# Token rows of r and k loaded apart from v, another order on GpSimd, three weight splits moved to VectorE

### Which function is being tuned?

```python
for t in range(S):
    kt, vt, rt = (k[:, :, t], v[:, :, t], r[:, :, t])
    cur = np.einsum('bhd,bhe->bhde', u[None] * kt, vt)
    y[:, :, t] = np.einsum('bhd,bhde->bhe', rt, state + cur)
    state = w[None, :, :, None] * state + np.einsum('bhd,bhe->bhde', kt, vt)
...
h = x @ w_in;  g = np.maximum(h, 0) + alpha * np.minimum(h, 0);  x = g @ w_out       # first layer
h = x @ w_in2; g = h * np.tanh(softplus(h));                     out = g @ w_out2    # second layer
```

### What was edited?

The token rows of r and k get a transfer and semaphores of their own, one chunk ahead, that wait for the products and `k_state` of the chunk that had the buffer; v's transfer alone waits for the attention products. GpSimd's order within a chunk changes. The first three low parts of the weights go from GpSimd (one in each of chunks 1 to 3) to VectorE (after units 16, 17 and 18), and weights 3 to 5, whose raw buffers those free, are loaded later.

```diff
-        pool_slots = (0, 1, 2, 6, 10, 14, *range(STEPS, 2 * STEPS - len(last_slots)))
+        pool_slots = (6, 10, 14, *range(STEPS, 2 * STEPS - len(last_slots)))
...
-            def load_tokens(c):
+            def load_rk(c):
+
+                reached(sp, s_rk, c - 1)
+                reached(sp, kstate_done, c - 1)
+                sp.dma_start(rkv_tok[:, c % 2, 0:2], rkv[c, :, 0:2]).then_inc(rk_in[c % 2], 16)
+
+            def load_v(c):
 
                 reached(sp, av_done, PAIRS * (c - 1))
-                reached(sp, s_rk, c - 1)
-                sp.dma_start(rkv_tok[:, c % 2], rkv[c]).then_inc(tok_in[c % 2], 16)
+                sp.dma_start(rkv_tok[:, c % 2, 2], rkv[c, :, 2]).then_inc(v_in[c % 2], 16)
...
+            load_rk(2)
             for c in range(2, CHUNKS_PER_TILE + 1):
+                load_rk(c + 1)
                 load_rows(c)
-                load_tokens(c)
+                load_v(c)
                 fill_holes(sp, c - 2)
-                load_weights(c + 1)
-
-            c = CHUNKS_PER_TILE + 1
-            load_rows(c)
-            fill_holes(sp, c - 2, (0,))
-            load_tokens(c)
-            weights_after = {6: range(6, 10), 7: range(10, 14), 8: range(14, 16)}
-            for c in range(6, CHUNKS):
+
+            weights_after = {5: range(3, 6), 6: range(6, 10), 7: range(10, 14), 8: range(14, 16)}
+            for c in range(CHUNKS_PER_TILE + 1, CHUNKS):
+                if c + 1 < CHUNKS:
+                    load_rk(c + 1)
                 load_rows(c)
-                fill_holes(sp, c - 2)
-                load_tokens(c)
+                fill_holes(sp, c - 2, (0,) if c == CHUNKS_PER_TILE + 1 else (0, 1))
+                load_v(c)
                 for i in weights_after.get(c, ()):
                     load_weights(i)
...
             def keys_of(c, par, x):
 
                 reached(pool, score_done, 4 * c + 2 * x - 2)
+                if isinstance(c, int) and c == CHUNKS_PER_TILE + 1:
+                    pool.wait_ge(key_done, 2 * c)
...
@@ gpsimd, first_tile @@
                     queries_of(c, par, 0)
                     scale_for_state(c, par, uses)
+                    queries_of(c, par, 1)
                     rows_for_state(c, par, 0)
-                    queries_of(c, par, 1)
+                    products(c + 1, 1 - par, (c + 1) // 2 + 1)
                     rows_for_state(c, par, 1)
-                    products(c + 1, 1 - par, (c + 1) // 2 + 1)
-                    if c < CHUNKS_PER_TILE:
-                        split_lo(c - 1)
...
@@ gpsimd, chunk @@
                 keys_of(c, par, 0)
                 queries_of(c, par, 0)
+                scale_for_state(c, par, uses)
                 rows_for_state(c, par, 0)
                 for i in slots:
                     split_lo(i)
-                scale_for_state(c, par, uses)
                 keys_of(c, par, 1)
                 queries_of(c, par, 1)
-                rows_for_state(c, par, 1)
                 if not last:
                     products(c + 1, 1 - par, uses + par)
+                rows_for_state(c, par, 1)
...
@@ vector, first_tile, after a unit's scores are picked @@
+                    if c == CHUNKS_PER_TILE:
+                        split_lo(p)
...
@@ tensor: score, at p == 0 @@
                         pe.wait_ge(kstate_done, c + 1)
+                        pe.wait_ge(v_in[par], 16 * (c // 2 + 1))
...
```

More of the change, by code:

```diff
@@ L171, in build @@
         rows_in = [sem(f"rows_in{i}") for i in range(2)]
-        tok_in = [sem(f"tok_in{i}") for i in range(2)]
+        rk_in = [sem(f"rk_in{i}") for i in range(2)]
+        v_in = [sem(f"v_in{i}") for i in range(2)]
         raw_in = [sem(f"raw_in{i}") for i in range(RAW)]
@@ L337, in _ @@
                 sp.dma_start(w_pow[HALF * q:HALF * q + D, 0], decay[q]).then_inc(s_decay, 16)
-            load_tokens(0)
+            load_rk(0)
             sp.dma_start(bonus_tok[:], bonus.partition_broadcast(P)).then_inc(s_small, 16)
@@ L341, in _ @@
             load_rows(0)
+            load_v(0)
             load_weights(0)
             sp.dma_start(neg_slope[:], slope).then_inc(s_small, 16)
+            load_rk(1)
             load_rows(1)
-            load_tokens(1)
+            load_v(1)
             load_weights(1)
             load_weights(2)
+            load_rk(2)
             for c in range(2, CHUNKS_PER_TILE + 1):
+                load_rk(c + 1)
                 load_rows(c)
-                load_tokens(c)
+                load_v(c)
                 fill_holes(sp, c - 2)
-                load_weights(c + 1)
-            c = CHUNKS_PER_TILE + 1
-            load_rows(c)
-            fill_holes(sp, c - 2, (0,))
-            load_tokens(c)
-            weights_after = {6: range(6, 10), 7: range(10, 14), 8: range(14, 16)}
-            for c in range(6, CHUNKS):
+            weights_after = {5: range(3, 6), 6: range(6, 10), 7: range(10, 14), 8: range(14, 16)}
+            for c in range(CHUNKS_PER_TILE + 1, CHUNKS):
+                if c + 1 < CHUNKS:
+                    load_rk(c + 1)
                 load_rows(c)
-                fill_holes(sp, c - 2)
-                load_tokens(c)
+                fill_holes(sp, c - 2, (0,) if c == CHUNKS_PER_TILE + 1 else (0, 1))
+                load_v(c)
                 for i in weights_after.get(c, ()):
@@ L426, in products @@
             def products(c, par, uses):
-                pool.wait_ge(tok_in[par], 16 * uses)
+                pool.wait_ge(rk_in[par], 16 * uses)
                 reached(pool, s_diag, c)
```

### What did one profiled run look like?

One profiled execution on the slowest core, in us unless ns is written; L12 is line 12 of the kernel. 1 busy time (PEld: TensorE's weight loads), 2 busy tenths in 40 slices (PEclk: granted clock), 3 DMA queues, 4 the chain that ended last, 5 costly groups with the idle time before them and its releaser, 6 DMA issues.

```text
span 1038.9 us, 24306 instructions
## 1 busy us (share of the span) xinstructions
PE 983.7 (95%) x9476; PEld 805.0 (77%) x9476; DVE 676.2 (65%) x1418; ACT 644.9 (62%) x1456; POOL 376.6 (36%) x666
## 2 busy tenths in 40 slices
PE   4857977999999999999999999999999999999998
PEld 3755756888788887888877888888888888888886
DVE  6644888656656566665655343887777777777775
ACT  6645544555454555545544566887768777787775
POOL 7675766466655666676550142000000000000000
PEclk9999989999999999999999999999999999999999
DMA  4331332121122112111200333000000000000000
GB/s 140 89 93 44 111 97 73 44 74 44 45 78 65 44 44 74 51 52 44 75 30 26 146 92 110 27 31 31 31 1 31 30 30 0 0 30 1 32 0 31
DMA packets 21158, 54.32 MB, mean 52 GB/s; under 512 B 4544, under 2 KB 9280, under 8 KB 21056
## 3 DMA queue, kind: packets, MB, share of 16 engines
q1 hardware_dynamic: 19184, 43.43, 14.0%
q10 hardware_dynamic: 1872, 9.49, 2.3%
HBM read 41.10 MB, written 9.44 MB: 49 GB/s over the span
## 4 chain that ended last, share of the span: by engine, by line
PE 88%; DVE 3%; POOL 3%; DMA 2%; issue 1%; ACT 1%; SPq 1%; ACTq 0%; DVEq 0%; POOLq 0%
PE acc L970 38%; PE hid L954 27%; PE lev L954 9%; PE lev L1012 7%; PE tok L1029 2%; DVE w_lo L645 2%; PE tok L1034 2%; DMA arena<-rkv 2%; POOL arena L282 1%; PE lev L996 1%; DVE scores L562 1%; POOL w_lo L423 1%; PE hid L1012 1%; DMA arena<-rk_t 1%; ACT scores L810 1%
## 5 line engine op out<-in xcount | busy, mean ns | idle before, releaser
L954 PE MATMUL hid<-x_parts,w_hi 128*128 128x512 f32 x864 | 293.8, 394 | 16.1 <-DVE w_lo L645 12.5
L970 PE MATMUL acc<-g_hi,w_hi 128*128 128x512 f32 x576 | 233.2, 405 | 0.0
L970 PE MATMUL acc<-g_hi,w_lo 128*128 128x512 f32 x576 | 224.8, 390 | 0.0
L954 PEld LDWEIGHTS hid<-x_parts,w_hi 128*128 128x128 f32 x864 | 164.6, 191 | 52.0 <-issue 17.3
L651 DVE SCALAR_TENSOR_TENSOR hid<-relu_neg,neg_slope,hid 128x512 f32<-128x512 f32 x96 | 72.5, 755 | 170.3 <-ACT hid L847 170.3
L846 ACT ACTIVATE relu_neg<-hid 128x512 f32<-128x512 f32 x96 | 57.2, 596 | 195.9 <-PE hid L954 195.9
L954 PE MATMUL hid<-x_parts,w_lo 128*128 128x512 f32 x432 | 170.2, 394 | 0.0
L970 PE MATMUL acc<-g_lo,w_hi 128*128 128x512 f32 x576 | 162.1, 390 | 0.0
L562 DVE COPY_PREDICATED scores<-mask,lev 128x128 f32<-128x128 int8 x425 | 151.8, 357 | 11.4 <-issue 0.3
L970 PEld LDWEIGHTS acc<-g_hi,w_hi 128*128 128x128 f32 x576 | 108.0, 187 | 23.7 <-issue 0.2
L970 PEld LDWEIGHTS acc<-g_lo,w_hi 128*128 128x128 f32 x576 | 108.1, 188 | 23.2
(11 more groups left out here) (91 smaller groups left out, 1458.3 us busy)
## 6 DMA issues: line engine op xcount, KB each, us to landing
arena<-rkv SPq DMA_DIRECT2D x24, 576.0 KB, 4.1
w_raw<-weights SPq DMA_DIRECT2D x32, 384.0 KB, 3.6
arena<-rk_t SPq DMA_DIRECT2D x48, 192.0 KB, 3.5
x_dram<-result ACTq DMA_DIRECT2D x6, 768.0 KB, 3.4
arena<-x_dram SPq DMA_DIRECT2D x6, 768.0 KB, 4.4
out<-result ACTq DMA_DIRECT2D x6, 768.0 KB, 3.3
x_parts<-y SPq DMA_DIRECT2D x141, 16.0 KB, 1.8
bonus_tok<-bonus SPq DMA_DIRECT2D x1, 192.0 KB, 5.5
```

Source lines behind the costliest of these rows:

```text
L954: last = nc.tensor.matmul(to[:, 0:TILE], w[:, j, kt * P:(kt + 1) * P], x[:, par, kt], start=x is x_hi and w is w_hi and kt == 0, stop=x is ...
L970: last = nc.tensor.matmul(acc[d][:, 0:TILE], w[:, j, cols], g[:, j % RING], start=j == 0 and g is g_hi and w is w_hi, stop=j == STEPS - 1 ...
```

### How fast was the old version?

| | |
|---|---|
| median of three runs | 1041.17 us (1032.89 to 1050.87) |
| the profiled execution | 1040.61 us, span 1038.9 us |
| TensorE busy | 983.7 us, 95% |
| VectorE, ScalarE, GpSimd busy | 65%, 62%, 36% |
| chain that ended last, by engine | TensorE 88%, VectorE 3%, GpSimd 3%, transfers 2% |

### What did the forecast say?

It took the first stage to be bound by a chain around TensorE's work, 17.2 us a chunk, with TensorE busy throughout after 220 us. Sum: 1041 - 15 + 3 - 6 = 1023 us, range 1011 to 1035 us.

### Did it help?

Change in run time: -2.6%.

| | before | after |
|---|---|---|
| median | 1037.89 us (4 executions, 1032.89 to 1050.87) | 1009.17 us (4 executions, 1007.87 to 1010.13) |
| profiled execution's span | 1038.9 us | 1008.4 us |
| start of the first dense product (up product of step 0) | 88.28 us | 76.05 us |
| start of the up product of step 24 | 248.81 us | 218.34 us |

The ratio is 0.9738, with a 95% interval of 0.9685 to 0.9791; it is taken over the fast executions, which leaves out the one at 1050.87 us. The prediction said 1023 us, and at least 1011.

The account below looks back on a forecast made before the run.

Parts of the forecast that it names:

- 12 us forecast (15 won, 3 given back): First stage: 4 to 5 us less for each of three chunks, about 1 at the first; 3 us added for VectorE splits.
- 12.5 was forecast: First stage: some 12.5 us a chunk instead of 17.2, with r and k transfer, products and split off the chain.
- The three new splits on VectorE, priced at 3 us: End of the first stage: three VectorE splits of 1 us, dear only if GpSimd is busy; 3 us added.
- the term for the held splits: Splits at 139 and 171 us cost TensorE 12.5 us; GpSimd's new order leaves more gaps; only 6 us taken back.
- The remark on the queue: Held splits at 139 and 171 us: `rows` still queue behind weights, so only 6 us are taken back.
- The price of a hold: Splits at 139 and 171 us: the two together cost TensorE 12.5 us, by its waits.
- The way to slower: Three new splits each held about 10 us, plus another later: 1041 - 15 + 30 = 1056 us; slower by over 2%: 0.04.
- The reading of "3.8 us for the queries": First stage: TensorE stands still 3.8 us in one wait, taken to be for the queries.

### Why was the prediction wrong?

(A split is the computing of the low part of a weight, on VectorE or GpSimd, 0.95 us on VectorE when nothing disturbs it; a split is held when it lasts far longer because GpSimd is at work; a step is one of the 96 steps of the first dense layer, which follow the first stage; `k_state` is GpSimd's scaling of keys for the state update.) The main cause of the measured outcome: 18.2 of the 30.5 us that the profiled executions differ by come after the first stage, because VectorE's splits of weights are no longer held for 10 us behind an unbroken run of GpSimd: two lasted 10.08 and 10.61 us before, none over 2.1 us after. The other 12.2 us are a shorter first stage. The prediction took 12 us for the first stage and only 6 for the holds.

- **The first stage was right: 12 us forecast (15 won, 3 given back), 12.2 measured** (first dense product at 76.05 against 88.28 us). Its terms were less right than their sum, which is in part luck. A chunk takes 13.95 us where 12.5 was forecast, since the transposed rows, queued behind six small copies, now close the chain. The three new splits on VectorE, priced at 3 us, took 0.95 to 1.11 us each, and none was held. The loads apart alone start the first dense product at 80.42 us, the moved splits alone at 83.30 us, and the new order alone at 92.50 us, which is later than before. Loads and moved splits with the old order start it at 74.91 us: the order adds nothing to them. (Three kernels that are alike up to there start it at 74.34, 75.01 and 76.05 us, so less than 2 us tells nothing.)
- **The step that failed is the term for the held splits: "rows still queue behind weights, so I take back only 6 us".** It measured 18.2 us. The remark on the queue had no weight: with the early loads GpSimd waited at most 1.8 us for any rows. What made GpSimd late was its wait for the token rows of the next chunk, loaded together with v and therefore released only by the attention products: before, 158.4 us in 22 waits of up to 9.9 us, among them 3.62 and 9.09 us just ahead of the two held splits. Released late, it ran products, keys, queries, rows, split, `k_state`, keys and queries without a pause for 16.2 us, and VectorE's splits that came 7.0 and 6.4 us into these runs waited for their end. With the r and k rows one chunk ahead GpSimd waits for TensorE's scores instead, 37 times and up to 4.8 us, and in the whole change its runs last at most 9.7 us. Shown from both sides: with the early loads alone, 1014.4 us, no split over 1.6 us, and 142.3 us from step 0 to step 24 as in the whole change (160.5 before); with the wait for v's rows put back ahead of the products in a kernel that takes 1010.3 us without it, 1016 to 1033 us and three splits held 9.45 to 9.88 us. The early loads are not the only way: with the old loads and GpSimd's new order 12 of 14 executions show no long hold in their times, though GpSimd still runs unbroken for 17.7 us. There the splits came 4.2 to 5.0 us into the run and were let in, or in its last 2.4 us and waited for its end, and lasted at most 3.1 us.
- **The price of a hold was also read too low.** The table of waits has 12.5 us for two. By the starts of the steps two holds and the slow stretches behind them cost 16.9 us (8.6 around steps 9 and 10, 8.3 around steps 13 and 14), because TensorE, idle for 6 us at a time, came back at the lower of its two clocks: the granted clock was 0.50 from 149.5 to 154 us and again from 182 to 185 us, before it rose. By these rows the two slow stretches cost an estimated 4.2 us, and 12.5 + 4.2 is 16.7. The last 1.3 us came at step 6.
- **The holds are a matter of chance, and the spread before said so.** Of 25 executions of the kernel before, seven took 1032 to 1035 us, twelve 1040 to 1044 and six 1049 to 1051: steps of about 9 us, the price of one hold. Of 13 more, one took 1025.4 us, one step further down. After, four executions lie within 2.3 us. The prediction read one profile with two holds and didn't ask why three executions of one kernel differ by 18 us. With GpSimd made to wait for the split in two chunks of the kernel before, and nothing else changed, seven of ten executions took 1023.4 to 1024.1 us. So about 14 us of the gain (1023.4 to 1009.2) are there in every execution, and the rest is the zero to three holds that an execution of before happened to have; that the lower groups stand for fewer holds is worked out from the times, since only executions with two were profiled.
- **The way to slower** (each new split held about 10 us, 1056 us) did not happen, and not because GpSimd was out of work, as the forecast had it: two of the three met its keys and were let in at once (0.95 and 1.11 us). The 30 us in that sum are the price of the three new holds alone, though its text names a fourth.
- **The reading of "3.8 us for the queries"** was wrong without consequence: that wait is for VectorE's scaling in the first chunk, and it is still there, 3.7 us.

One page of the Trainium skill bears on this, "SBUF — State Buffer", in its section "SBUF: two separate sides": a GpSimd operation that reads SBUF and a VectorE operation with two SBUF inputs take one shared pair of ports as "an exclusive lock, not a bandwidth split", for the whole instruction. The runs agree for single instructions: where the two met, GpSimd's queries took 3.15 us in place of 2.42 while VectorE's split of 0.95 us took 2.0. They also show a wait across many GpSimd instructions in a row, 9 us and more.

What is not settled is why one split is let in and another held. In the profiles a split that met GpSimd's run was let in within about 1.2 us or not before the run ended: every split of over 2.3 us, long or short, ended 0.81 or 0.82 us behind the end of GpSimd's run. In the kernel before, splits that came 1.4 and 1.9 us into the queries were held over 9 us, but in the kernel with the added pauses one that came 1.5 us into them was let in at once, in a run of 18.3 us, and after, splits that came 0.8 us into them were let in about 1.1 us later. It is not the VectorE operation (scalar_tensor_tensor in the place of tensor_tensor was held as long, 10.2 and 10.8 us), and not that GpSimd runs back to back as such (eight extra GpSimd operations in a row in the second dense layer delayed no VectorE operation over 1 us).

The profiles narrow it down further. Take GpSimd's run as unbroken while its pauses stay under 0.15 us, and ask how long it had lasted when a VectorE split arrived, up to 215 us and over all profiled executions. All 56 splits that came in its first 5.8 us were let in within 1.2 us. All 35 that came 6.6 us or later into it ended about 0.8 us behind its end. Of the seven between, three were held (5.90, 6.18 and 6.44 us) and four let in (5.86 twice, 6.05 and 6.55 us). That fits every outcome above: before, the held splits came 7.0 and 6.4 us into runs of 16.2 us; after, runs last at most 9.7 us and splits come up to 3.2 us or 9.4 us and more into them, so none waits long; with the new order and the old loads they come 4.2 to 5.0 us into a run of 17.7 us, or 15.4 us and later. It is a description of these splits and not a rule for all operations: in the second dense layer another VectorE operation came 7.5 us into a run of eight extra GpSimd operations and a split, and was delayed by 0.85 us. What in the chip makes the difference stays open.

### What carries over to other kernels?

When repeated times of one kernel stand in groups with equal steps, look in the profile for one event that costs a step, here a VectorE operation of 10 us that is normally 1 us, and price it by when the following steps start rather than by the table of waits. An engine off the critical path can cost time by being late: what counts is whether it works in short pieces that its consumers release or in one long catch-up run, and a transfer that bundles early data with late data makes it late. Split such a transfer by what releases each part, and reorder only after that: here the reorder alone made the first stage 4 us longer and took away most of the long holds only by moving the moment at which splits arrive, and beside the split loads it was worth nothing measurable.

### What was not expected of the hardware?

- A 0.95 us VectorE split with two SBUF inputs was held up to 9.9 us across rows, a split, `k_state`, keys and queries on GpSimd, although GpSimd's instructions there are 0.4 to 1.85 us long. At other times it came in within such a run after 0.2 to 1.2 us.
- Both lose when they meet: GpSimd's keys at the end of the first stage took 4.32 us in place of 2.43 us while two VectorE splits of 0.95 us ran.
- TensorE stopped for 6 us at the full clock and then ran 10 us stretches at a mean granted clock of 0.77 and 0.73 and, in the kernel with the wait for v's rows put back, 0.66: at the lower level matmuls of 512 columns lasted 0.63 us in place of 0.39.
- The same clock can take back a gain elsewhere: with some small copies queued later, the first dense product started 3.6 us earlier, and TensorE, having stood still for part of the stretch from 84 to 88 us, then ran at a granted clock of 0.52 and 0.50 for 6.5 us and lost 3.1 us of it.
